# Recurrent gate attention and two expert layers on one core: chunk 1's gate rows made apart, its loads put ahead, and the decay tables built by another engine

## The chip, the cores and the metric

One NeuronCore of a Trainium2 chip runs the whole program. The metric is the device time of one execution in microseconds (us). Engines are named as in the profile: PE is TensorE (PEld its weight loads), DVE is VectorE, ACT is ScalarE, POOL is GpSimd, SP is SyncE; SPq and ACTq rows are the DMA issues of those engines.

## What is computed

Three stages follow each other. The change lies in the first, a gated recurrence over 768 steps for 4 batches of 8 heads:

```python
for t in range(S):
    m_new = np.maximum(f_gate[:, :, t] + m, i_gate[:, :, t])
    f_stab = np.exp(f_gate[:, :, t] + m - m_new)
    i_stab = np.exp(i_gate[:, :, t] - m_new)
    C = f_stab * C + i_stab * outer(v_t, k_t)
    n = f_stab * n + i_stab * k_t
    y[:, :, t] = sigmoid(o_gate_t) * (C @ q_t) / max(abs(n . q_t), 1.0)
```

Its 3072 output rows of 320 numbers go through a layer of 8 experts (one expert per row, by argmax), and then through a gated layer of width 1536.

## The kernel before

The recurrence is computed in 6 chunks of 128 steps (`c`), each of 4 units, one per batch (`b`). A unit holds 8 heads in 3 groups (`g`) of 3, 3 and 2. For each group PE makes a decay exponent `p_d` from two tables, `lb[b]` and `gb[b]` (`scores`, L921), and the scores `p_s` from `kq[b]` and `qd[b]` (L924); ACT takes the exponential of `p_d` (`exps`, L541); DVE multiplies the two (`probs`, L708); PE multiplies by the values (`values`, L947), by the carried state (`carried`, L934), and updates the state (`update`, L969). POOL copies the values `v1` (L458) and scales the keys `ks` (L463) that `values` and `update` read, and scales the old state (L475). One unit behind, PE transposes the result (`transposes`, L980) and makes the router's logits (L987). A bank `p_t` is shared by those transposes and by the gate tables that `other_tables` writes.

The decay tables `gb[b]` (128 x 8 heads x 128) and `lb[b]` (128 x 128) have a constant part and four data rows. The constant part is built once per batch: `gb[0]`, `lb[0]` by DVE (L872, L873), `gb[3]`, `lb[3]` by ACT in eight instructions (L594, L595), and 1 and 2 copied from 3 by POOL (L502, L503). The data rows change with each chunk: `load_src` (L168) and `load_cum` (L176), two small DMAs each, copy them from the tensor `rows`. `rows` is made by DVE from the gates: `maxima` runs the scans, and `gate_rows` (L676 to L687) writes the rows in three parts, for columns 0 to 128 (chunk 0) at once, and for columns 128 to 768 (chunks 1 to 5) one part in each of the units 0, 1 and 2 of chunk 0. `rows_ready` counts two for each range, so it is 4 when the third part is written. `gate_exps` (ACT) and `other_tables` (PE) turn the same gates into the factors `tab` and `dec_rows` for chunks 1 to 5 in the last two units of chunk 0; DVE makes `ends` for it (`chunk_ends`, L700) and copies the result out of `p_t` (L729, L730; `tab_copied`).

The order of the work is written out by hand: each engine has its own program, and semaphores tie them. SP issues, in this order, the gates, the four parts of `o` (3.9 MB in all), and for each batch `kv`, `kq`, three `qd`, `cum` and `src`; then it waits for `rows_ready` to be 4 and goes into a loop over chunks (`load_chunk`): `src`, `kq`, `qd` for each batch, each after the scores that read the old ones. ACT issues `kv` of the next chunk (`load`) and, from chunk 1 on, `cum` of the next chunk (`load_gate`). In chunk 0 it issues them for batches 0, 1 and 2 in unit 2, after a wait for `rows_ready` 4, and for batch 3 in unit 3. Ahead of its first unit PE runs matmuls on the identity (`warm`, L906), and six more before the first scores of units 1 to 3 of chunk 0.

Of the kernel before, what the change touches and what calls it, by code (L numbers as in the profile page):

```python
# [6 lines left out]
P = 128  # L7
# [27 lines left out]
O_PARTS = (slice(0, 5), slice(5, 11), slice(11, 18), slice(18, NU))  # L35
# [113 lines left out]
def load_qk(eng, keep, kq_d, c, b):  # L149

    unit = kq_d[bass.ds(c * B + b, 1), :, :].rearrange("u r n -> r (u n)").rearrange("r (g t) -> r g t", t=P)
    eng.dma_start(keep.kq[b][:], unit).then_inc(keep.qk_in[b], 16)
    for j in range(SG):
        ng, rows = len(range(j, H, SG)), slice(j * DH, (j + 1) * DH)
        eng.dma_start(keep.qd[b][rows, j * NG:j * NG + ng, :], unit[rows, NG:NG + ng, :]).then_inc(keep.qk_in[b], 16)
# [24 lines left out]
def attention(nc, keep, ig_d, fg_d, o_d, wr_d, kq_d, kv_d, xs_d, w1_d, w2_d):  # L180

    with ExitStack() as stack:
# [37 lines left out]
        xt = m.sb("xt", [P, KF + 1, P])  # L220
        slot = Slot(nc, keep.wt_at, 0)
# [81 lines left out]
        GB_PARTS = (2, 2, 2, H + 1)  # L303
# [24 lines left out]
        def _(sp):  # L328
# [13 lines left out]
            for n, us in enumerate(O_PARTS):  # L342
                sp.dma_start(keep.x_all[:, us.start + 1:us.stop + 1, 0:DM], o_d[:, us.start:us.stop, :]).then_inc(o_in[n], 16)
            load_kv(sp, keep, kv_d, 0, 0)
            sp.wait_ge(q_cleared[0], 1)
            load_qk(sp, keep, kq_d, 0, 0)
            sp.wait_ge(gb_ready[0], GB_PARTS[0])
            sp.wait_ge(rows_ready, 2)
            load_cum(sp, keep, 0, 0)
            load_src(sp, keep, 0, 0)  # L350
            for b in range(1, B):
# [3 lines left out]
                for n in (range(1, B) if b == B - 1 else (b,)):  # L355
                    sp.wait_ge(gb_ready[n], GB_PARTS[n])
# [5 lines left out]
            sp.wait_ge(rows_ready, 4)  # L362
            with sp.Fori(1, NC - 2) as c:
                load_chunk(c)
# [6 lines left out]
        def _(pool):  # L371
# [60 lines left out]

            def route_tables():
# [17 lines left out]
            def chunk(c, highs=False):  # L451
                first_chunk = isinstance(c, int) and c == 0
                for b in range(B):
# [14 lines left out]
                    if first_chunk:  # L468
                        pool.sem_inc(old_done, 1)
                        if b == 0:  # L470
                            route_tables()
# [28 lines left out]
            pool.wait_ge(gb_ready[3], GB_PARTS[3])  # L500
            for b in (1, 2):
                nc.gpsimd.tensor_copy(gb[b][:], gb[3][:].bitcast(F32)).then_inc(gb_ready[b], 1)  # L502
                nc.gpsimd.tensor_copy(keep.lb[b][:], key_of[:]).then_inc(gb_ready[b], 1)  # L503
# [18 lines left out]
        def _(act):  # L522
# [44 lines left out]
            def gate_exps(n, cols):  # L567

                act.wait_ge(wlog_ready, n + 1)
                nc.scalar.activation(wlog[:, cols], wlog[:, cols], ACT.Exp).then_inc(exp_tab, 1)  # L570
                act.wait_ge(rows_ready, 2 * n + 1)
# [1265 lines left out]
```

## Time and profile before

| | |
|---|---|
| median of 3 runs | 898.35 us (898.23 to 899.74) |
| the profiled execution's own time | 892.49 us |
| its span | 890.9 us |
| PE busy | 850.7 us (95%) |
| DVE busy | 390.0 us (44%) |
| ACT busy | 279.9 us (31%) |
| POOL busy | 308.8 us (35%) |
| mean granted TensorE clock | 0.98 |

The profiled execution's time is its span and 1.6 us around it. It lies 5.9 us under the median of the runs that were timed; what comes out of the trace is a difference, and that difference is put against the median. In views of the order of time a row is: start in us, duration in us, engine, line, operation, output<-input and shape, count, and in square brackets the idle time before it and what ended it. A row with a count above 1 merges neighbours, and its duration runs from the first one's start to the last one's end.

### The profile page before, as it was taken

The numbers are of one execution on the slowest core, as the hardware profiler recorded it, in microseconds if no ns is written. First come the engines' busy times: TensorE is split into PE (matmuls) and PEld (weight loads), VectorE is DVE, ScalarE is ACT, GpSimd is POOL, SyncE is SP. The second block draws the span as 40 slices with busy tenths as digits, with TensorE's granted clock in tenths as the row PEclk, the third lists the DMA queues.
The fourth block names the chain that finished last, engine by engine and source line by source line (L and its number), as shares of the span: only waits on it lengthen the run. The fifth ranks groups of instructions, "written<-read, shape, count | busy, mean of one in ns | idle before, by whom it ended". The sixth has DMA issues, their size and how long they took to land.

```text
span 890.9 us, 16530 instructions
## 1 busy us (share of the span) xinstructions
PE 850.7 (95%) x4993; PEld 755.0 (85%) x4994; DVE 390.0 (44%) x790; ACT 279.9 (31%) x593; POOL 308.8 (35%) x302
## 2 busy tenths in 40 slices
PE   5979999977999999999998999999999999999996
PEld 4969888866898998998997888888888888888885
DVE  6758888886423223332234652322323232232222
ACT  6224444440323323323324432222222222222221
POOL 7313345533788888887010101101101101100101
PEclk8979999997999999999999999999999999999998
DMA  8345589707666666368211001000000000000000
GB/s 290 86 127 165 151 225 276 208 36 236 192 206 185 185 181 191 80 214 173 54 63 40 24 1 36 30 4 32 30 9 27 29 19 17 29 0 1 30 1 29
DMA packets 39167, 87.08 MB, mean 98 GB/s; under 512 B 6504, under 2 KB 24280, under 8 KB 38616
## 3 DMA queue, kind: packets, MB, share of 16 engines
q1 hardware_dynamic: 23688, 38.80, 15.4%
q0 software_dynamic: 11344, 40.30, 14.9%
q10 hardware_dynamic: 4096, 7.51, 2.8%
q8 instruction: 20, 0.33, 0.1%
q14 instruction: 19, 0.16, 0.1%
HBM read 69.84 MB, written 16.34 MB: 97 GB/s over the span
## 4 chain that ended last, share of the span: by engine, by line
PE 74%; DVE 1%; issue 1%; POOL 0%; ACT 0%; DMA 0%; POOLq 0%; SPq 0%; ACTq 0%; DVEq 0%
PE bank L1660 29%; PE bank L1602 11%; PE bank L1674 5%; PE bank L1676 5%; PE bank L1675 5%; PE bank L1619 4%; PE bank L1621 4%; PE bank L1620 4%; PE bank L1611 3%; PE bank L1603 2%; PE bank L1591 1%; PE bank L1647 1%; POOL out L1240 0%; PE bank L1702 0%; DMA ys_sorted<-ey 0%
## 5 line engine op out<-in xcount | busy, mean ns | idle before, releaser
L1660 PE MATMUL bank<-wt 128*128 (+1 forms) x1152 | 274.9, 391 | 1.8 <-DVE eh L1552 1.1
L1660 PEld LDWEIGHTS bank<-wt 128*128 128x128 f32 x1152 | 213.3, 188 | 43.6 <-DVE eh L1552 1.5
L1552 DVE TENSOR_TENSOR eh<-bank,sg 128x512 f32<-128x512 f32 x72 | 49.8, 691 | 214.9 <-PE bank L1660 193.2
L1602 PE MATMUL bank<-wt,exh 128*128 (+1 forms) x310 | 94.7, 403 | 1.5 <-DVE exl L1493 1.4
L1234 POOL TENSOR_TENSOR yg<-yg,order 128x384 f32<-128x384 f32 x24 | 20.4, 869 | 217.1 <-DMA yg<-ys_sorted 216.9
L135 POOL TENSOR_TENSOR wt<-raw,wt 128x2048 f32 (+2 forms) x21 | 89.0, 4239 | 5.0 <-POOL wt L127 3.7
L1674 PE MATMUL bank<-wt,ehh 128*128 128x320 f32 x288 | 90.0, 312 | 0.6 <-DVE ehl L1554 0.6
L1391 ACT CAST ehh<-eh 128x512 fp32r<-128x512 f32 x72 | 44.6, 620 | 142.9 <-DVE eh L1552 142.9
L1676 PE MATMUL bank<-wt,ehl 128*128 128x320 f32 x288 | 89.0, 309 | 0.0
L1675 PE MATMUL bank<-wt,ehh 128*128 128x320 f32 x288 | 88.9, 309 | 0.0
L1509 DVE TENSOR_TENSOR ehl<-bank,ehh 128x512 fp32r<-128x512 f32 x62 | 39.9, 686 | 109.4 <-ACT ehh L1354 109.4
L1388 ACT ACTIVATE sg<-bank 128x512 f32<-128x512 f32 x72 | 43.1, 598 | 139.9 <-PE bank L1660 139.9
L1619 PE MATMUL bank<-wt,ehh 128*128 x248 | 79.1, 319 | 1.8 <-DVE ehl L1509 1.8
L1240 POOL DMA_INDIRECT out<-ey,order x12 | 11.9, 988 | 193.8 <-ACT ey L1378 192.0
L1621 PE MATMUL bank<-wt,ehl 128*128 x248 | 76.6, 309 | 0.0
L1620 PE MATMUL bank<-wt,ehh 128*128 x248 | 76.5, 309 | 0.0
L1554 DVE TENSOR_TENSOR ehl<-eh,ehh 128x512 fp32r<-128x512 f32 x72 | 49.9, 693 | 49.3 <-ACT ehh L1391 49.3
L1602 PEld LDWEIGHTS bank<-wt,exh 128*128 128x128 f32 x310 | 56.7, 191 | 12.3 <-issue 2.1
L541 ACT ACTIVATE wgt<-p_d 128x384 f32<-128x384 f32 (+1 forms) x72 | 32.7, 455 | 83.0 <-PE p_d L921 42.4
L1674 PEld LDWEIGHTS bank<-wt,ehh 128*128 128x128 f32 x288 | 54.1, 188 | 3.0 <-ACT ehh L1391 0.8
L1675 PEld LDWEIGHTS bank<-wt,ehh 128*128 128x128 f32 x288 | 54.1, 188 | 2.2
L947 PE MATMUL p_y<-v,prb 128*128 128x41 f32 x384 | 52.5, 276 | 3.6 <-DVE prb L708 3.3
(260 smaller groups left out, 1408.5 us busy)
## 6 DMA issues: line engine op xcount, KB each, us to landing
raw<-in_w POOLq DMA_DIRECT2D x7, 1280.0 KB, 11.4
kq<-in_kq SPq DMA_DIRECT2D x24, 360.0 KB
raw<-in_w POOLq DMA_DIRECT2D x7, 1024.0 KB, 6.9
kv<-in_kv ACTq DMA_DIRECT2D x20, 320.0 KB, 3.8
yg<-ys_sorted SPq DMA_DIRECT2D x24, 192.0 KB, 2.9
wt<-in_w POOLq DMA_DIRECT2D x16, 256.0 KB, 4.0
xin<-xs_sorted SPq DMA_DIRECT2D x21, 192.0 KB, 3.1
ys_sorted<-ey SPq DMA_DIRECT2D x21, 192.0 KB, 1.9
```

The lines of the kernel that those rows point to most:

```text
L135: nc.gpsimd.tensor_tensor(dst, raw, high.bitcast(F32), ALU.subtract).then_inc(keep.w_ready, 1)
L947: last = nc.tensor.matmul(intra[:, h, :], prb[j][:, hh, :], v1[b][:, h, :], start=True, stop=True)
L1552: nc.vector.tensor_tensor(gt[f % 2], p_v[:], sg[f % 2][:], ALU.mult).then_inc(gt_done, 1)
L1554: nc.vector.tensor_tensor(ghl[f % 2], gt[f % 2], ghh[f % 2].bitcast(F32), ALU.subtract).then_inc(ghl_done, 1)
L1602: nc.tensor.matmul(p_h[n][:], lhs, wt[:, bass.ds(at + (col + n * HW), HW)], start=(i == 0), stop=False)
L1619: nc.tensor.matmul(p_y, hh[:, f, :], wt[:, bass.ds(at + (L2HI + f * DM), DM)], start=(f == 0), stop=False)
L1620: nc.tensor.matmul(p_y, hh[:, f, :], wt[:, bass.ds(at + (L2LO + f * DM), DM)], start=False, stop=False)
L1621: last = nc.tensor.matmul(p_y, hl[:, f, :], wt[:, bass.ds(at + (L2HI + f * DM), DM)], start=False, stop=(f == FB - 1))
L1660: last = nc.tensor.matmul(to[:], w, x, start=(i == 0), stop=(i == len(pairs) - 1))
L1674: nc.tensor.matmul(p_o[b], ghh[f % 2][:, tok], oh[:, f, :], start=(f == 0), stop=False)
L1675: nc.tensor.matmul(p_o[b], ghh[f % 2][:, tok], ol[:, f, :], start=False, stop=False)
L1676: last = nc.tensor.matmul(p_o[b], ghl[f % 2][:, tok], oh[:, f, :], start=False, stop=(f == GB - 1))
```

## The change

1. `gate_rows` is split in three ranges instead of two: 0 to 128, 128 to 256 (chunk 1), made by DVE right after `maxima(P, S)` ahead of the first `probs`, and 256 to 768 (four chunks) in the units of chunk 0 as before. `rows_ready` reaches 4 with chunk 1's rows and 6 with all.
2. SP loads chunk 1's `kq`, `qd`, `cum` and `src` of each batch in a piece of its own, behind the loads of chunk 0; the loop over chunks starts at 2. ACT no longer issues `cum` in chunk 0.
3. Chunk 0's first loads: `kq` of batch 0 no longer behind its `kv`; `src` ahead of `cum`, then `kv`; the three `qd` of batch 0 issued by ACT.
4. `gb[b]` and `lb[b]` of 1, 2 and 3 are built by POOL, each by one two-input addition and one cast (`decay_rows_of`); that of batch 3 in chunk 0 behind the first `ks`, ahead of `route_tables`. `lb[0]` is made by ACT. ACT's eight instructions for `gb[3]` go, with the table load ahead of them; a one-column sigmoid (`spare`) draws the sigmoid's table in early.
5. `lowb` and `allb` (L769, L770) are made in unit 2 of chunk 0 instead of unit 0; `o` is cut in 5, 7, 7, 5 instead of 5, 6, 7, 6; 36 warm matmuls at the start instead of 28.

```diff
@@ SP @@
+            load_qk(sp, keep, kq_d, 0, 0, (0,))
+            sp.wait_ge(lb0_ready, 1)
+            sp.wait_ge(rows_ready, 2)
+            load_src(sp, keep, 0, 0)
+            sp.wait_ge(gb_ready[0], GB_PARTS[0])
+            load_cum(sp, keep, 0, 0)
             load_kv(sp, keep, kv_d, 0, 0)
-            sp.wait_ge(q_cleared[0], 1)
-            load_qk(sp, keep, kq_d, 0, 0)
-            sp.wait_ge(gb_ready[0], GB_PARTS[0])
-            sp.wait_ge(rows_ready, 2)
-            load_cum(sp, keep, 0, 0)
-            load_src(sp, keep, 0, 0)
...
-            sp.wait_ge(rows_ready, 4)
-            with sp.Fori(1, NC - 2) as c:
+            for b in range(B):
+                sp.wait_ge(scores_done, (B + b) * NG + NG)
+                sp.wait_ge(inter_done, B + (b + 1))
+                load_qk(sp, keep, kq_d, 1, b)
+                if b == 0:
+                    sp.wait_ge(rows_ready, 4)
+                load_cum(sp, keep, 1, b)
+                load_src(sp, keep, 1, b)
+            sp.wait_ge(rows_ready, 6)
+            with sp.Fori(2, NC - 2) as c:
@@ POOL @@
+            def decay_rows_of(b):
+                nc.gpsimd.tensor_tensor(gb[b][:], late_of[:].to_broadcast([P, H, P]), head_of[:].to_broadcast([P, H, P]), ALU.add)\
+                    .then_inc(gb_ready[b], 1)
+                nc.gpsimd.tensor_copy(keep.lb[b][:], key_of[:]).then_inc(gb_ready[b], 1)
...
                         if b == 0:
+                            decay_rows_of(3)
                             route_tables()
...
-            pool.wait_ge(gb_ready[3], GB_PARTS[3])
             for b in (1, 2):
-                nc.gpsimd.tensor_copy(gb[b][:], gb[3][:].bitcast(F32)).then_inc(gb_ready[b], 1)
-                nc.gpsimd.tensor_copy(keep.lb[b][:], key_of[:]).then_inc(gb_ready[b], 1)
+                decay_rows_of(b)
@@ ACT @@
+            act.wait_ge(q_cleared[0], 1)
+            load_qk(act, keep, kq_d, 0, 0, range(1, 1 + SG))
             act.wait_ge(decay_made, 14)
-            for h in range(H):
-                nc.scalar.activation(gb[3][:, h, :], late_of[:, 0, :], ACT.Identity, bias=head_of[:, h, :]).then_inc(gb_ready[3], 1)
-            nc.scalar.copy(keep.lb[3][:], key_of[:]).then_inc(gb_ready[3], 1)
+            nc.scalar.activation(spare[:], key_of[:, 0:1], ACT.Sigmoid)
+            nc.scalar.copy(keep.lb[0][:], key_of[:]).then_inc(lb0_ready, 1)
...
-                    elif b >= 2:
-                        if b == 2:
-                            act.wait_ge(rows_ready, 4)
-                        for n in ((0, 1, 2), (3,))[b - 2]:
-                            load_gate(c + 1, n)
@@ DVE @@
                 if first_chunk and b < B - 1:
-                    gate_rows(P, S, b)
-                if very_first:
+                    gate_rows(2 * P, S, b)
+                if first_chunk and b == 2:
                     dve.wait_ge(low_ready, 2)
...
             maxima(P, S)
+            for part in range(3):
+                gate_rows(P, 2 * P, part)
             seat_tables()
@@ PE @@
-            warm(p_y[:, 0:P], 28)
+            warm(p_y[:, 0:P], 36)
```

SP's issues behind the last loads of chunk 0. Before (`qd3`, `gb3`, `lb3` are tables of batch 3; `rows` is the tensor that `gate_rows` fills; names ending in 0 belong to batch 0 of chunk 1):

```order
L155 DMA qd3_57<-in_kq 40x256
L176 DMA gb3<-rows 1x8x128 [waits gb_ready3,gb_ready2,gb_ready1]
L176 DMA gb3<-rows 1x8x128
L168 DMA lb3<-rows 8x128 x2
L363 UNCONDITIONAL_BRANCH [waits rows_ready]
L363 ISA
L168 ISA [waits scores_done]
L168 DMA lb0<-rows 8x128
```

and of the changed kernel:

```order
L177 DMA gb3<-rows 1x8x128
L169 DMA lb3<-rows 8x128 x2
L153 DMA kq0_50<-in_kq 120x768 [waits inter_done,scores_done]
L156 DMA qd0_54<-in_kq 40x384 x2
L156 DMA qd0_54<-in_kq 40x256
L177 DMA gb0<-rows 1x8x128 [waits rows_ready]
L177 DMA gb0<-rows 1x8x128
L169 DMA lb0<-rows 8x128 x2
L153 DMA kq1_51<-in_kq 120x768 [waits inter_done,scores_done]
```

The wait for `rows_ready` stood ahead of all of chunk 1's loads and now, with a lower count to reach, stands behind chunk 1's first `kq` and `qd`.

POOL around the first scaled keys (`ks0`; `v10` is the value copy of unit 0, and `low_82` and `zrow` begin `route_tables`, behind which unit 1's value copy follows). Before:

```order
L504 MEMSET qd3_57 120x1152
L458 COPY v10<-kv0_58 128x8x40
L463 TENSOR_TENSOR ks0<-kv0_58,tab 128x320
L435 MEMSET low_82 128x128
L436 MEMSET zrow 128x384
```

and now:

```order
L519 MEMSET qd3_57 120x1152
L474 COPY v10<-kv0_58 128x8x40 [waits intra_done,cst_ready,kv_in0]
L479 TENSOR_TENSOR ks0<-kv0_58,tab 128x320 [waits upd_done,tab_copied]
L445 TENSOR_TENSOR gb3<-late_of_75,head_of_76 128x1024
L447 CAST lb3<-key_of_74 128x128
L451 MEMSET low_82 128x128
L452 MEMSET zrow 128x384
```

Two instructions, one of them of 1024 columns, now stand ahead of `route_tables` and of unit 1's value copy.

## Rows read from the trace of the kernel before

**Rows 1.** The page's chain that ended last, by engine:

```profile
PE 74%; DVE 1%; issue 1%; POOL 0%; ACT 0%; DMA 0%; POOLq 0%; SPq 0%; ACTq 0%; DVEq 0%
```

**Rows 2.** Busy time by stretch: start:end, length, PE, PEld, DVE, ACT, POOL, clock, DMA share, GB/s

```profile
12.00:14.00 2.00, 1.80 (x17) 1.61 (x15) 1.97 (x3) 2.00 (x2) 2.00 (x3) 1.00 0.99 403
...
18.85:22.50 3.65, 3.65 (x8) 1.97 (x8) 0.63 (x2) 1.37 (x4) 0.00 (x0) 0.50 0.92 230
...
24.60:47.80 23.20, 23.20 (x176) 21.00 (x174) 18.44 (x44) 7.12 (x17) 5.56 (x19) 1.00 0.26 70
...
50.00:51.31 1.31, 1.31 (x8) 1.16 (x7) 0.00 (x0) 0.00 (x0) 0.00 (x0) 0.55 0.05 9
51.31:55.71 4.40, 0.00 (x1) 0.00 (x1) 1.79 (x5) 0.38 (x1) 0.23 (x1) 0.50 0.47 129
55.71:60.30 4.59, 4.59 (x13) 3.53 (x14) 2.28 (x7) 1.74 (x4) 3.03 (x5) 0.50 0.41 118
```

**Rows 3.** PE in order of time, start and chunk boundary

```profile
5.60 8.20 PE L906 MATMUL p_y<-ident 128*128 128x128 f32 x56 [5.60 <-POOL ident L412]
18.85 0.66 PE L921 MATMUL p_d<-gb,lb 128*128 128x384 f32 x1 [5.04 <-DMA lb<-rows]
...
31.21 0.80 PE L947 MATMUL p_y<-v,prb 128*128 128x41 f32 x6
...
48.98 0.39 PE L1006 MATMUL p_t<-ends,spread 32*120 32x72 f32 x2 [0.34 <-DVE ends L700]
...
50.04 1.27 PE L947 MATMUL p_y<-v,prb 128*128 128x41 f32 x6
55.71 0.69 PE L921 MATMUL p_d<-gb,lb 128*128 128x384 f32 x1 [4.40 <-DMA qd<-in_kq]
...
61.05 0.88 PE L934 MATMUL p_i<-cst,kq 120*128 120x123 f32 x6
...
64.26 0.42 PE L921 MATMUL p_d<-gb,lb 128*128 128x384 f32 x1
...
67.36 0.88 PE L934 MATMUL p_i<-cst,kq 120*128 120x123 f32 x6
```

**Rows 4.** SP's DMA issues in order of time

```profile
11.09 1.37 SPq L168 DMA_DIRECT2D lb<-rows  x2
...
51.25 1.47 SPq L155 DMA_DIRECT2D qd<-in_kq  x3
```

**Rows 5.** The waits of SP's queue, 0 to 65 us: total, times, longest

```profile
SPq L363 <- DVE rows L687: 18.8, 1, 18.8
```

**Rows 6.** ACT in order of time: the exponential's table, and six DMA issues

```profile
16.00 1.28 ACT L541 ACT_TABLE_LOAD   x1
...
48.57 4.77 ACTq L176 DMA_DIRECT2D gb<-rows  x6
```

**Rows 7.** DVE in order of time: gate rows, two equal shapes, tables, ends

```profile
6.16 0.28 DVE L676 TENSOR_TENSOR src<-src,cum 32x128 f32<-32x128 f32 x1
...
11.29 1.00 DVE L664 TENSOR_TENSOR dec<-fg,mx 32x640 f32<-32x640 f32 x1
12.22 1.65 DVE L665 TENSOR_TENSOR src<-ig,mx 32x640 f32<-32x640 f32 x1
...
33.98 0.63 DVE L769 CAST lowb<-low 128x128 bf16<-128x128 f32 x1
...
48.56 0.27 DVE L700 TENSOR_TENSOR ends<-in_group,cum 32x72 f32<-32x72 f32 x1
```

**Rows 8.** POOL in order of time: table copies, and unit 1's value copy

```profile
11.58 1.61 POOL L502 CAST gb<-gb 128x1024 fp32r<-128x1024 f32 x1
...
17.01 0.29 POOL L503 CAST lb<-key_of 128x128 fp32r<-128x128 f32 x1
...
26.18 0.44 POOL L458 COPY v<-kv 128x320 f32<-128x320 f32 x1
```

**Rows 9.** The page's costliest groups: POOL's two-input operation of 2048 columns

```profile
L135 POOL TENSOR_TENSOR wt<-raw,wt 128x2048 f32 (+2 forms) x21 | 89.0, 4239 | 5.0 <-POOL wt L127 3.7
```

More of the change, by code:

```diff
@@ L34 @@
 O_FIRST = (RAW - 2 * F2) // DM
-O_PARTS = (slice(0, 5), slice(5, 11), slice(11, 18), slice(18, NU))
+O_PARTS = (slice(0, 5), slice(5, 12), slice(12, 19), slice(19, NU))
 PADS = 2 * B + 3
@@ L146, in first_low_part, with load_qk @@
     nc.vector.tensor_tensor(low, raw, high.bitcast(F32), ALU.subtract).then_inc(keep.w_ready, 1)
-def load_qk(eng, keep, kq_d, c, b):
+def load_qk(eng, keep, kq_d, c, b, parts=range(1 + SG)):
     unit = kq_d[bass.ds(c * B + b, 1), :, :].rearrange("u r n -> r (u n)").rearrange("r (g t) -> r g t", t=P)
-    eng.dma_start(keep.kq[b][:], unit).then_inc(keep.qk_in[b], 16)
-    for j in range(SG):
+    if 0 in parts:
+        eng.dma_start(keep.kq[b][:], unit).then_inc(keep.qk_in[b], 16)
+    for j in (n - 1 for n in parts if n):
         ng, rows = len(range(j, H, SG)), slice(j * DH, (j + 1) * DH)
@@ L220, in attention @@
         xt = m.sb("xt", [P, KF + 1, P])
+        spare = m.sb("spare", [P, 1])
         slot = Slot(nc, keep.wt_at, 0)
@@ L302, in attention @@
         gb_ready = [m.sem(f"gb_ready{b}") for b in range(B)]
-        GB_PARTS = (2, 2, 2, H + 1)
+        GB_PARTS = (1, 2, 2, 2)
+        lb0_ready = m.sem("lb0_ready")
         sig_ready = m.sem("sig_ready")
@@ L354, in _ @@
                 load_qk(sp, keep, kq_d, 0, b)
-                for n in (range(1, B) if b == B - 1 else (b,)):
-                    sp.wait_ge(gb_ready[n], GB_PARTS[n])
+                sp.wait_ge(gb_ready[b], GB_PARTS[b])
                 load_cum(sp, keep, 0, b)
@@ L567, in gate_exps @@
             def gate_exps(n, cols):
-                act.wait_ge(wlog_ready, n + 1)
+                act.wait_ge(wlog_ready, 2 * n + 1)
                 nc.scalar.activation(wlog[:, cols], wlog[:, cols], ACT.Exp).then_inc(exp_tab, 1)
-                act.wait_ge(rows_ready, 2 * n + 1)
+                act.wait_ge(rows_ready, 4 * n + 1)
                 nc.scalar.activation(cum[:, cols], cum[:, cols], ACT.Exp).then_inc(exp_tab, 1)
@@ L610, in chunk @@
                         load_gate(c + 1, b)
-                    elif b >= 2:
-                        if b == 2:
-                            act.wait_ge(rows_ready, 4)
-                        for n in ((0, 1, 2), (3,))[b - 2]:
-                            load_gate(c + 1, n)
             chunk(0, 0)
+            act.wait_ge(rows_ready, 5)
             with act.Fori(0, (NC - 2) // 2) as i:
@@ L872, in _ @@
             nc.vector.tensor_tensor(gb[0][:], late_of[:].to_broadcast([P, H, P]), head_of[:].to_broadcast([P, H, P]), ALU.add).then_inc(gb_ready[0], 1)
-            nc.vector.tensor_tensor(keep.lb[0][:], key_of[:], key_of[:], ALU.max).then_inc(gb_ready[0], 1)
             maxima(P, S)
+            for part in range(3):
+                gate_rows(P, 2 * P, part)
             seat_tables()
@@ L916, in scores @@
                         pe.wait_ge(gb_ready[b], GB_PARTS[b])
+                        if b == 0:
+                            pe.wait_ge(lb0_ready, 1)
                     pe.wait_ge(qk_in[b], c * 64 + 64)
```

## The prediction

> **What bounds the kernel.** I read the chain that ended last first: PE makes up 74% of it and no other engine over 1% [rows 1]. The kernel is TensorE's program; only where PE stands still, or runs at the lower of its two clock levels, is there anything to gain. So next PE in order of time over the stretch that the change touches, the first 68 us [rows 3]. The reader is to see two holes. At the start PE ends its warm matmuls at 13.80 and stands until 18.85, when `lb` of chunk 0 lands. At the border of chunks 0 and 1 it stands for 4.40 us, until 55.71, for a `qd` of chunk 1. Between the holes it is full: from 24.6 to 47.8 it is busy 23.20 of 23.20 us at clock 1.00 [rows 2], so nothing done there by DVE, ACT or POOL costs anything while it stays ahead of PE. Third, the clock [rows 2]: 0.50 (1.2 GHz) in 18.85 to 22.50; 0.55 on average already in 50.00 to 51.31, so it fell before the second hole opened, behind the stretch of small table transposes; 0.50 through the hole and until 60.30.
>
> What made the second hole: SP stood 18.8 us for the last gate row of DVE [rows 5], which is made in unit 2, and only then began chunk 1's loads; the last `qd` of batch 0 was issued by 52.72 [rows 4], and PE started 3.0 us later. ACT had the same wait, and then six issues from 48.57 to 53.34 [rows 6], with the exponential of chunk 0's last group behind them on its queue. Both causes have to go for the hole to close, and the change takes both: chunk 1's rows are made alone, SP loads `cum` too, ACT issues none in chunk 0.
>
> **The sum, part by part.**
>
> *The hole at the border.* After its chunk 0 issues, SP goes straight to chunk 1 in the thirties; one batch takes kq, three qd, and four row issues, about 5 us (0.4 + 1.5 [rows 4], and two pairs of 1.4). Batch 0 is asked for 15 us before PE wants it; batch 3 can be issued only after its own scores at about 48 and is wanted three units later, at 6.3 us each (one `carried` to the next, 61.05 to 67.36 [rows 3]). ACT is free when the last group of chunk 0 comes. I take the whole idle time: **-4.4 us**. What is late next is DVE's copy of the tables out of `p_t`, which PE waits for ahead of its transposes; it waited behind ACT's late exponential, and follows `ends` within 2 us once that is gone, about when PE gets there. Nothing taken.
>
> *The clock there.* Six matmuls of L947 took 1.27 at the lower level, 0.80 at the upper [rows 3]: 0.5 us. The stretch from first scores to `carried` took 61.05 - 55.71 = 5.34, and 67.36 - 64.26 = 3.10 a unit later: 2.2 us. Together 2.7 us now. With the hole closed the small transposes are still there, and the clock fell before the hole; so I let it fall again, and stay down as long as it did at the start once PE worked, 3.65 us [rows 2]. At the ratio 5.34/3.10 = 1.72 that costs 3.65 x (1 - 1/1.72) = 1.5 us. Change **-1.2 us**; bounds 0 (down as long as now) and -2.7 (it never falls).
>
> *The wait for `ends`.* PE waits 0.34 for L700 [rows 3], and on DVE `lowb` and `allb` now stand ahead of it: 0.63 [rows 7] and about 0.1. Against it stand two gate rows of 512 instead of 640 columns, by the sizes a fifth shorter: 0.3 in all. **+0.4 us**.
>
> *The start.* `lb` landed last, and the DMA engines were full: 403 GB/s in 12 to 14 [rows 2]. `kv` of batch 0 (128 x 640 x 4 bytes, 0.33 MB) now stands behind the rows instead of ahead: 0.8 us at that rate. Bounds: 0, if the landing hangs on something else; 1.5, the time by which the last row issue moves up, since the qd issues leave SP and `kv` goes behind. I take **-0.8 us**: first scores at 18.05. ACT's exponential table is loaded by 17.28 [rows 6] even if nothing there moves, so the dropped table load, the eight dropped instructions, the early sigmoid, the new cut of `o` and three more issues on ACT come to 0; if that cover went, each 1 us of later sigmoids past 0.8 us would be 1 us. Eight more warm matmuls at 8.20/28 = 0.29 us [rows 3] end at 16.1 at the latest, 2 us before the scores: 0 too. I let the clock be as before in the start.
>
> *DVE's new rows.* Six operations of 0.28 [rows 7], with gaps 1.9 us, between 16.2 and the seat tables. They end at 18.7 with those; the first `probs` can start at about 20.0 (20.8 before, less 0.8). Cost 0, cover 1.3 us.
>
> *POOL.* No trace row shows the addition that builds `gb`. From 2048 columns in 4.24 us [rows 9] I take 2.1 us; bounds 1.6, the cast of the same 1024 columns [rows 8], and 3.4, that estimate stretched as L665 was against L664 (1.65 to 1.00, equal shapes [rows 7]). Two of them replace two casts: +1.0 on the way to unit 0's value copy, which ended at 18.7 and is read at about 23.8. The third, with a cast of 0.29 [rows 8], adds 2.4 ahead of unit 1's value copy: 26.18 + 2.4 - 0.8 = 27.8, done 28.2. PE reads it at 31.21 - 0.8 = 30.4 [rows 3]. Cost 0, cover 2.2 us. The waits for `lb0_ready` and `rows_ready` 2 hold back what stands behind them on SP (rows, `kv`, all of unit 1), but not past 9.5, where SP stood before too.
>
> But the trace shows DVE and POOL in each other's way: L665 took 1.65 while POOL's cast ran from 11.58 to 13.19, and the equal L664 took 1.00 [rows 7, 8]. As a mechanism of this kernel: if an addition on POOL and a two-input operation on DVE never overlap, POOL's first (12.3 to 14.4) pushes L665 back, and its second (17.7 to 19.8) stands ahead of the six new rows. Then DVE reaches the first `probs` at 22.5, not 18.7; the product is there at 23.1, PE wants it at 23.8; and unit 1's value copy slips to about 29.8, against 30.4. Still covered, by 0.7 and 0.6 us. The Trainium skill has this as a rule that speaks against the change: its page "SBUF — State Buffer", section "SBUF: two separate sides", calls the port pair that VectorE and GpSimd share an exclusive lock that is held for a whole instruction, the other engine fully blocked. By that rule the start gains no more than 0.8 + 0.7 us even if the clock were kind; without it, up to 2.3.
>
> Sum: -4.4 - 1.2 + 0.4 - 0.8 = **-6.0 us**. Against the profiled execution's own 892.49 that is 886.5; against the median 898.35 it is **892.4 us**. The 5.9 us between those two I can't explain from one trace; I assume that it is outside these 68 us.
>
> **The rivals.** About 0.2% (1.8 us) is what a measurement of this kernel can tell from no change.
>
> *The clock is kinder.* It doesn't fall at the border (-1.5 more), and comes back sooner at the start, where PE's idle gap shrinks from 5.0 to some 2 us (-0.7 more): sum -8.2, 890.2 us. For it: it fell only 1.2 us before the hole. Against: the same transposes, and the wait for `ends` grows. Chance 0.23.
>
> *A new wait takes part of it.* The start gives nothing (0 instead of -0.8), the clock costs what it did (0 instead of -1.2), and one of the thin covers breaks for 1 us (`p_t`'s copy, or unit 1's values): -4.4 + 0.4 + 1 = -3.0, 895.3 us. For it: covers of 0.6 us from one execution. Chance 0.19.
>
> *The loads were not the limit.* Chunk 1's transfers land late however early they are issued, or another wait of like length stands behind. Then -0.8 and +0.4: about 898 us. Against: the DMA engines are busy 26% from 24.6 to 47.8 [rows 2]. Chance 0.04.
>
> *GpSimd becomes the bound, and it is slower.* Place: unit 0 and 1. If each addition takes 3.4 us, DVE's rows and first `probs` slip by 2.6 more, the first `tab` and `ks` with them, and the third addition another 1.3: values of unit 0 are 1.9 late, of unit 1 some 3 more, and each gap brings the clock down for 1.5 to 2. That is +8.5 against -6.0: about +2.5, 900.9 us. It decides where unit 1's value copy comes over 6 us after PE wants it, or over 3 with two falls of the clock. Against: a cover of 0.6 even with the two engines exclusive. Chance 0.04.
>
> **How the numbers follow.** The forecast keeps 0.50. Its range, from the bounds of clock and start, is 890.2 to 894.4; the kinder clock reaches to 889, the new wait to 896. Range 889.0 to 896.0, which leaves out the last two rivals and some of the tails. Faster by over 0.2%: the first three cases, 0.92; within: 0.04; slower: 0.04.
>
> **What would show it.** In the changed profile: first scores near 18.0, ended by a row's landing; no PE idle time over 0.5 us between chunk 0 and 1; SP's chunk 1 issues in the thirties; ACT's last exponential of chunk 0 at about 47; `carried` of chunk 1 near 55 instead of 61.05; the granted clock low for 3 to 4 us around 50 to 54. On POOL three additions of 2.1 us, possibly drawn out to 3 or more beside DVE. It is wrong if PE waits for `v`, `prb` or `p_t`'s copy for over 1 us in chunk 0, or if the clock stays low for over 5 us after the border.

## The result, and the profile after

| | before | after |
|---|---|---|
| median of 20 executions each | 894.15 us (891.97 to 906.12) | 891.48 us (883.68 to 908.60) |
| ratio | | 0.992, 95% interval 0.989 to 0.995 |
| the profiled execution's own time | 892.49 us | 902.78 us |

The ratio leaves out executions that took over 1.5% more than the fastest of their kernel, four of the changed one and one of before; over all twenty the means are 896.5 and 891.4 us.

The kernel is faster, and its median lies inside the range, but the medians moved by 2.7 us where 6.0 were forecast, and the spread is the larger news: nine of the twenty executions took 883.7 to 887.1 us, all below the fastest of before, and the other eleven 890.2 to 908.6. The profiled one is of those, 10.3 us above the profiled one of before. PE of the changed kernel in order of time shows that the border did what was forecast of it, and that something else took it back:

```profile
5.60 10.13 PE L919 MATMUL p_y<-ident 128*128 128x128 f32 x72 [5.60 <-POOL ident L422]
18.43 0.42 PE L936 MATMUL p_d<-gb,lb 128*128 128x384 f32 x1 [2.70 <-DMA gb<-rows]
...
53.10 0.39 PE L1021 MATMUL p_t<-ends,spread 32*120 32x72 f32 x2 [0.25 <-DVE ends L712]
55.60 0.67 PE L936 MATMUL p_d<-gb,lb 128*128 128x384 f32 x1
61.13 0.88 PE L949 MATMUL p_i<-cst,kq 120*128 120x123 f32 x6
...
238.22 0.63 PE L1634 MATMUL bank<-wt,ehh 128*128 x1 [9.22 <-issue]
```

Against [rows 3] the reader is to see: the first scores at 18.43 and no longer 18.85; no bracket, so no wait, at 55.60, where 4.40 us of hole stood; and yet `carried` of chunk 1 at 61.13, as late as before (61.05). The clock says why, by stretch (columns as in [rows 2]):

```profile
18.43:19.50 1.07, 1.07 (x4) 0.80 (x5) 0.97 (x4) 0.67 (x2) 1.07 (x3) 1.00 0.75 185
20.00:33.00 13.00, 13.00 (x55) 11.75 (x54) 4.28 (x12) 1.31 (x5) 8.27 (x24) 0.50 0.68 181
34.00:53.00 19.00, 18.85 (x145) 16.84 (x144) 16.18 (x42) 6.62 (x16) 0.81 (x1) 1.00 0.40 111
54.00:60.50 6.50, 6.50 (x24) 5.18 (x23) 3.38 (x11) 1.81 (x4) 3.00 (x5) 0.50 0.21 58
```

At the start the clock was at its upper level when PE began, fell, and stayed at the lower one (1.2 GHz) until about 33 with PE busy throughout; behind the border, where no hole was, it fell again, from 53.8 to 60.7.

The last row of PE's view is 170 us behind everything the change touches: a hole of 9.22 us in the expert stage. "Issue" there means that the profile names no releaser. PE's next matmuls read `ehh` and `ehl`; VectorE (first fence) is late with `ehl`, and GpSimd (second fence) tells why:

```profile
225.63 1.93 DVE L1479 TENSOR_TENSOR moved<-moved,pos_all 128x24 f32<-128x24 f32 x1
...
228.06 4.29 DVE L1500 TENSOR_SCALAR chosen_gate<-chosen_gate 128x24 f32<-128x24 f32 x1
...
232.96 3.85 DVE L1504 TENSOR_TENSOR pay<-sum_exp,chosen_gate 128x24 f32<-128x24 f32 x1
236.73 1.27 DVE L1524 TENSOR_TENSOR ehl<-bank,ehh 128x512 fp32r<-128x512 f32 x2
```

```profile
225.62 1.90 POOL L127 CAST wt<-raw 128x2048 f32 x1 [2.54 <-DMA raw<-in_w]
227.80 4.51 POOL L135 TENSOR_TENSOR wt<-raw,wt 128x2048 f32 x1 [0.28 <-POOL wt L127]
232.26 2.18 POOL L98 DMA_DIRECT2D raw<-in_w  x3
234.43 2.33 POOL L127 CAST wt<-raw 128x2560 f32 x1
```

Three operations on 24 columns, 0.18 us each in the kernel before, end within 0.1 us of one of GpSimd's: L1479 with the cast (227.56 and 227.52), L1500 with the subtraction (232.35 and 232.31), L1504 with the second cast (236.81 and 236.76), having begun beside the DMA issues ahead of it. So VectorE was stopped by GpSimd, and it was 9.4 us later at `ehl` than in the kernel before, counted from the mark `id` below. The rule of the Trainium skill that the prediction weighed for the start ("SBUF — State Buffer", "SBUF: two separate sides": of a GpSimd operation and a VectorE one that has two inputs in SBUF or runs in a two-port mode, whichever begins first keeps the shared ports for its whole instruction) fits the first two, in a place where I did not apply it: L1479 began 0.01 us behind the cast, L1500 0.26 us behind the subtraction. The third goes further: L1504 began 1.47 us ahead of the second cast, beside the DMA issues, and ended with that cast all the same.

To compare profiles, the program is cut at five marks: `s0`, PE's first scores; `ends`, its last table matmul; `s1`, the first scores of chunk 1; `c1`, its `carried`; `id`, GpSimd's select of `identf` at the head of the expert stage; and the end of the span. Every number is a difference of two starts (us):

| kernel | s0 | s0 to ends | ends to s1 | s1 to c1 | c1 to id | id to end |
|---|---|---|---|---|---|---|
| before | 18.85 | 30.1 | 6.7 | 5.3 | 151.2 | 678.6 |
| before_look2 | 18.95 | 35.9 | 6.6 | 5.2 | 151.2 | 678.3 |
| after | 18.43 | 34.7 | 2.5 | 5.5 | 151.4 | 688.7 |
| after_again | 18.19 | 29.8 | 1.7 | 3.1 | 151.3 | 679.1 |
| after_third | 18.13 | 29.1 | 2.5 | 5.5 | 151.3 | 685.2 |
| filled | 19.86 | 28.6 | 1.7 | 3.1 | 151.4 | 691.0 |
| start_only | 18.71 | 28.9 | 6.5 | 6.0 | 162.7 | 690.0 |
| border_only | 18.85 | 35.9 | 1.7 | 3.1 | 151.5 | 678.5 |
| border_held | 18.76 | 30.1 | 1.7 | 3.1 | 150.8 | 677.4 |
| act_cum | 18.82 | 29.6 | 4.2 | 4.7 | 150.9 | 678.4 |
| qk_ahead | 18.90 | 30.6 | 5.0 | 4.8 | 151.1 | 678.4 |
| before_warmed14 | 19.21 | 30.4 | 6.7 | 3.1 | 151.4 | 680.2 |
| held | 18.46 | 28.9 | 1.7 | 4.7 | 151.3 | 678.4 |
| held_again | 18.49 | 28.9 | 2.3 | 6.0 | 156.0 | 680.2 |
| bridge | 18.22 | 28.9 | 1.7 | 3.1 | 151.3 | 678.4 |

Three things vary from execution to execution: the length of the low clock at the start (s0 to ends), the same at the border (ends to s1 and s1 to c1, and c1 to id where it lasts beyond c1, as in `held_again` and `start_only`), and the expert stage (id to end). From ends to c1 before takes 12.1 us; the changed kernel 4.7 with the clock up, 8.0 with it down.

### The profile page after: what moved, and what is told of

It is laid out like the page before. It is cut to its first block, busy times and chain, and to the rows that moved or that the text cites. A ratio compares the mean times of both kernels' runs of the same rounds, so it can differ in the third digit from the quotient of the medians.

```text
span 901.2 us, 16509 instructions
## 1 busy us (share of the span) xinstructions
PE 859.1 (95%) x5009; PEld 763.7 (85%) x5010; DVE 401.6 (45%) x795; ACT 276.3 (31%) x585; POOL 311.2 (35%) x304
## 4 chain that ended last, share of the span: by engine, by line
PE 73%; issue 2%; DVE 1%; ACT 0%; POOL 0%; DMA 0%; POOLq 0%; SPq 0%; ACTq 0%; DVEq 0%
PE bank L1675 29%; PE bank L1617 11%; PE bank L1689 5%; PE bank L1691 5%; PE bank L1690 5%; PE bank L1634 4%; PE bank L1636 4%; PE bank L1635 4%; PE bank L1626 3%; PE bank L1618 2%; PE bank L1606 1%; PE bank L1662 1%; POOL out L1255 0%; PE bank L1717 0%; DMA ys_sorted<-ey 0%
## 5 line engine op out<-in xcount | busy, mean ns | idle before, releaser
L1634 PEld LDWEIGHTS bank<-wt,ehh 128*128 128x128 f32 x248 | 47.2, 190 | 11.5 <-issue 11.5
L1689 PEld LDWEIGHTS bank<-wt,ehh 128*128 128x128 f32 x288 | 54.1, 188 | 3.0 <-ACT ehh L1406 0.8
```

Of the source, the lines that this page charges most:

```text
L1634: nc.tensor.matmul(p_y, hh[:, f, :], wt[:, bass.ds(at + (L2HI + f * DM), DM)], start=(f == 0), stop=False)
L1689: nc.tensor.matmul(p_o[b], ghh[f % 2][:, tok], oh[:, f, :], start=(f == 0), stop=False)
```

## The experiments

Each ran beside the kernel before on the same chip; a ratio is to that kernel's executions there, formed as above, with the 95% interval.

**The same kernel again, each half alone, and a longer warm-up.** `after_again` is the change unaltered.

> The changed kernel once more, to see how its times spread and what a second profile shows of the clock. Theory 1 (the hole at the border is closed for good, and what varies from run to run is how long TensorE's granted clock stays at the lower level, above all after the first scores): no idle time over 0.5 us at the border in any profile; in a run of the fastest group, near 884.5 us, the mean clock is 0.99 or more and the clock is back within 4 us of the first scores; in a run near 892.5 it is 0.98 and the clock stays low for some 14 us behind the first scores, as in the first profile of the changed kernel (19.5 to 33.5 us). Rival (the extra time of the 892 group lies in the expert layers, not near the change): the start looks the same in both groups.

Median 885.95 us (883.99 to 907.43, 6 executions), ratio 0.989 (0.984 to 0.993). The profiled one took 884.73: low clock for 3.4 us at the start, none at the border, and in the expert stage one short stop, L1504 at 1.90 us.

`border_only` takes the border part alone (rows of chunk 1 apart, all of its loads by SP):

```diff
-            sp.wait_ge(rows_ready, 4)
-            with sp.Fori(1, NC - 2) as c:
+            for b in range(B):
...
+                load_cum(sp, keep, 1, b)
+                load_src(sp, keep, 1, b)
...
-                    gate_rows(P, S, b)
+                    gate_rows(2 * P, S, b)
```

> The kernel before with the border's part of the change alone (chunk 1's rows apart, SP's loads ahead, no cum issues on ScalarE in chunk 0); the start as before. Theory 1: idle time at the border goes from 4.4 us to under 0.5, the clock there is low for 7 instead of 10 us: 5 to 6 us faster than before, and the start's clock as before (low until about 22.7), so fewer slow starts than the full change. Rival (the start's part does the work): under 2 us faster.

Median 890.97 us (884.94 to 904.23, 12), ratio 0.992 (0.988 to 0.995). No hole and no low clock at the border; but 17.1 us of low clock at the start, 35.9 us to `ends`.

`start_only` is the change with that border part undone:

```diff
-            for b in range(B):
...
-                load_cum(sp, keep, 1, b)
+            sp.wait_ge(rows_ready, 4)
+            with sp.Fori(1, NC - 2) as c:
...
-            for part in range(3):
-                gate_rows(P, 2 * P, part)
```

> The changed kernel with the border's part undone: SP and ScalarE load chunk 1 as before, the gate rows in two ranges as before. Theory 1: the hole of 4.4 us is back; first scores at 18.4; between 0.8 us faster and, where the clock falls into the first scores and stays low for 14 us, 4 us slower than before. Rival (the start's part does the work): 4 us or more faster.

Median 898.50 us (890.57 to 914.36, 13), ratio 1.001 (0.998 to 1.005). Its profiled execution, 914.36, has the hole of 4.6 us at the border, the low clock from 49.2 to 83.3, and a hole of 9.3 us in the expert stage.

`filled` is the change with a longer warm-up:

```diff
-            warm(p_y[:, 0:P], 36)
+            warm(p_y[:, 0:P], 54)
```

> The changed kernel with 54 warm matmuls instead of 36, which by 0.145 us each fill TensorE's gap of 2.7 us up to the first scores. Theory 1: the clock no longer falls behind the first scores; the start is worth 1 to 6 us against the changed kernel, depending on its run, so the median moves toward the fastest group, 884.5 us or a little under. Rival (the long low stretch comes from what TensorE does after the scores, small matmuls, and not from the gap): the clock falls between 19 and 23 us all the same and the median is as for the changed kernel.

Median 896.52 us (884.26 to 901.13, and one execution of 2199 that the ratio leaves out), ratio 0.994 (0.990 to 0.999). The warm matmuls ended at 20.1 and made the first scores 1.4 us late; the clock then stayed up until 187 us; and the expert stage had its hole again, 9.2 us, at 897.16 us in all. So the upper group can't be the clock at the start alone.

**GpSimd waits for the row scales.** `held` is the change with one wait in `split`:

```diff
                 pool.wait_ge(keep.raw_in[j], turn * 48 + 48)
+                if late:
+                    pool.wait_ge(pay_ready, 1)
                 for n in range(3):
```

> The changed kernel, with one wait more: GpSimd begins its first weight split of the expert stage (the cast and subtraction of 2048 columns, 1.90 + 4.51 us) only when VectorE has made its row scales. Theory: the slow half of the changed kernel's times (892 to 899 us, against 884 to 887) is the hole of 9.2 us in which VectorE's 128x24 operations stand beside that split (1.93, 4.29 and 3.85 us in place of 0.18), with the low clock behind it. Then the hole is gone in every execution: those operations at 0.2 to 0.5 us, the fast runs within 883.5 to 888 us with only the low clock at the start and at the border (3 to 20 us of half clock, at up to 0.4 us lost for each) left to spread them, median about 885.5, 8 to 12 us under the kernel before. GpSimd's split starts up to 10 us later than in the fastest run and must not stop TensorE, since it did as well at 229 us in the kernel before. Rival (the clock alone makes the two groups): the times still lie in two groups, a good part at 892 us and above. Rival (the split has no slack): a new wait of TensorE for the second expert's weights behind 240 us, and the median no better than 889.

Median 885.09 us (881.92 to 893.78, 6), ratio 0.990 (0.985 to 0.994). GpSimd in its profile (PE has no hole behind it):

```profile
220.04 1.90 POOL L127 CAST wt<-raw 128x2048 f32 x1 [3.79 <-DVE pay L1506]
222.22 4.58 POOL L135 TENSOR_TENSOR wt<-raw,wt 128x2048 f32 x1 [0.28 <-POOL wt L127]
```

> The changed kernel itself, beside the same kernel with the wait for the row scales. Theory (each execution draws whether GpSimd's first weight split meets VectorE's 128x24 operations, by when the weights land): its times lie in two groups again, 884 to 887 us and 892 to 895 us, with a quarter to a half of them in the upper one. Rival (the groups belong to the chip or the day, not to that meeting): on this chip it has one group, the same as the kernel with the wait.

Beside `held_again`, on the same chip, the change as it is took 883.7 to 886.9 us in eight executions and 893.3 to 898.8 in four: ratio 0.991 (0.988 to 0.994). The profiled one, 893.3, has a hole of 5.20 us at 228.27.

> The changed kernel with the wait for the row scales, a second time, on the same chip as the changed kernel. Theory: no execution with the hole of 9.2 us, so all but one in six within 882 to 888 us; what lies above comes from long stretches at the lower clock (3.4 to 34 us of them have been seen), whose cost is at most half their length. Rival (the wait does nothing, the six executions of the first try were lucky): the share above 891 us is the same as in the changed kernel, a quarter to a half.

Five at 881.5 to 887.1 and one at 893.37, ratio 0.991 (0.989 to 0.994). The one at 893.37 is the profiled one, and it has no hole; its clock was low for 17.1 us:

```profile
48.00:66.00 18.00, 18.00 (x71) 15.51 (x70) 8.05 (x20) 3.70 (x9) 4.88 (x8) 0.53 0.26 74
```

Four kernels with the wait (two below) took over 890 us in 2 of 24 executions, the change without it in 16 of 38, and `filled`, without it, in 8 of 11. So the hole makes most of the upper group, and a long low clock the rest. Of the first eleven over 890 us, three at 892.7 to 892.8 had a mean granted clock of 0.978 to 0.980, like the two with the wait (893.8 and 893.4, both 0.979), so the clock alone can explain them. Those at 892.9, 893.4 and 894.9 took longer at 0.982 to 0.984 than any execution with the wait at that clock (891.4 at most), and four took more than any with the wait.

> The kernel before with the wait for the row scales alone. Theory: the kernel before meets the split seldom, since its two groups (about 893 and 898 us) differ by the length of the low clock at the start and the border, so the wait changes little: median 892 to 895, both groups or the lower one, and the distance to the changed kernel with the wait stays 7 to 9 us. Rival (the upper group of the kernel before is the same hole): no execution above 895 us, and the median 892.5.

The kernel before with the same wait: 892.90 us, ratio 1.001 (0.998 to 1.004), and both groups still there, 891.8 to 893.0 and 898.2 to 899.2. The theory held, and the profiles show why. Measured from `id`, the weights let GpSimd begin 15.6 to 17.2 us later in nine profiles, of before and of kernels that leave ACT its loads and the start as it was; VectorE's row scales are done at 14.4 to 15.0. In the six profiles of the change, its halves and `filled`, without the wait, GpSimd begins at 13.1 to 13.6, in front of that end unless PE ran at the upper clock ahead of it, which brings the row scales to 13.4; of the two profiles of that kind `border_only` just escapes (scales at 13.4, GpSimd at 13.5), and `after_again` has its one short stop. The slowest transfer of those weights took 13.7 to 15.3 us from issue to landing in those nine, and 10.8 to 11.6 in the eleven others, those with the wait included. Why stays open: both halves of the change have the short one, and what they share is that DMA issues moved between ACT and SP in the first 60 us, 150 us earlier.

**The two causes at the border.** `act_cum` is `border_only` with `cum` left to ACT:

```diff
-                load_cum(sp, keep, 1, b)
...
+                        for n in ((0, 1, 2), (3,))[b - 2]:
+                            load_gate(c + 1, n)
```

> The kernel before with chunk 1's gate rows made apart and SyncE's loads of q, k and the key rows for chunk 1 ahead, but the eight small loads of the query-side rows left with ScalarE, six of them in one go behind unit 2 and two behind unit 3. Theory (both waits end together, so each alone keeps the hole): the issues hold ScalarE for 3.7 us again, the exponentials and so the copy of the table come late, and of the 4.4 us hole at the border 2 to 4 are left; median 893 to 897, 1 to 4 us under the kernel before. Rival (only SyncE's wait for the rows counted): no hole at the border, first group of chunk 1's scores without a gap, as in the kernel with the whole border part (884.9 to 893, median 891).

Median 894.60 us (888.23 to 908.47, 12), ratio 0.998 (0.996 to 1.001). ACT in its profile:

```profile
46.59 4.72 ACTq L176 DMA_DIRECT2D gb<-rows  x6
51.42 0.38 ACT L548 ACTIVATE wgt<-p_d 128x256 f32<-128x256 f32 x1 [5.08 <-issue]
```

SP's loads were there; the exponential of chunk 0's last group stood behind six issues, and of the 5.1 us between `ends` and s1 that the whole border part takes away, 2.5 were left.

`qk_ahead` is before with only chunk 1's first `kq` and `qd` issued ahead of SP's wait for the rows:

```diff
-            sp.wait_ge(rows_ready, 4)
-            with sp.Fori(1, NC - 2) as c:
+            for b in range(B):
...
+                load_qk(sp, keep, kq_d, 1, b)
+                if b == 0:
+                    sp.wait_ge(rows_ready, 4)
+                load_src(sp, keep, 1, b)
+            with sp.Fori(2, NC - 2) as c:
```

> The kernel before with one thing changed: SyncE issues chunk 1's first q and k ahead of its wait for the rows; the rows are still made with chunks 1 to 7 in one go by 51 us, and the query-side rows are still loaded by ScalarE. Theory (the q and k landed last at the border by little, rows and the query-side loads stand right behind them): the hole of 4.4 us shrinks by 0.3 to 1.5 us, and its releaser becomes the key rows or the query-side rows; median 0 to 2 us under the kernel before. Rival (q and k were all of it): the hole goes as with the whole border part, 6 to 7 us.

Median 897.51 us (889.83 to 903.50, 12), ratio 1.002 (0.998 to 1.006); ends to s1 is 5.0 instead of 6.7, and PE's wait of 3.19 us there is now ended by `gb<-rows`. In the times neither part of it can be told from the kernel before, although ends to c1 took 8.9 us in the profile of `act_cum` and 9.8 in that of `qk_ahead`, against 12.1. The two profiled executions (888.2 and 890.4) are among the shortest of their twelve; most of the others took 894 to 908 us at a mean clock of 0.980 or less. Why their clock is lower is not shown.

**The clock.** `held_filled` is `held` with 46 warm matmuls, and `bridge` is that with `ends` made ahead of `lowb` and `allb`, at the end of DVE's unit 2:

```diff
-                if first_chunk and b == B - 1:
-                    chunk_ends()
...
                 if first_chunk and b == 2:
+                    chunk_ends()
                     dve.wait_ge(low_ready, 2)
```

> The same wait, and 46 warming matmuls in place of 36, so that they last until 18.2 to 18.5 us, where the first scores begin (54 lasted until 20.1 and made those 1.4 us late; 36 end at 15.2 to 15.7). Theory of the clock (it falls at the start because TensorE idles for 2.7 to 3 us ahead of the first scores, and it comes back after 3 to 17 us as it happens): no low stretch at the start, first scores at 18.2 to 18.8, median 883.5 to 885, no run above 888. Rival (the small matmuls themselves bring the clock down): the low stretch behind 19 us is still there in the profile and the times are those of the kernel with the wait alone.

Median 886.22 us (884.18 to 889.51, 6), ratio 0.990 (0.986 to 0.993). First scores at 18.35 and the clock up from there to 48, and then low for 6.8 us at the border, though no hole was there.

> The changed kernel with the wait for the row scales and 46 warming matmuls, and with VectorE's product `ends` made ahead of two copies of 128x128 that nothing waits for yet, so that TensorE's last wait before the border (0.24 us) goes. Theory A (that small wait lets the clock fall behind it: it fell 0.6 to 1.8 us behind it in three of the profiles): no low stretch at 48 to 61 us, and no run above 887 us; median about 884. Theory B (the clock falls there by what else TensorE does, the small matmuls of the unit before, and the wait has no part in it): the wait is gone, the low stretch of 3 to 7 us is still there in the profile, times 884 to 889.5 as without it.

Median 885.45 us (883.19 to 888.41, 6), ratio 0.992 (0.991 to 0.994). The wait for `ends` is gone, and no low clock follows in its profile; but `after_again` and `filled` have the wait of 0.25 us and no low clock behind it either, and the times are those of `held_filled`. Between A and B this decides nothing.

`before_warmed` puts 30 warm matmuls into the hole of before, `before_warmed14` 14:

```diff
+                if isinstance(c, int) and c == 1 and b == 0 and g == 0:
+                    pe.wait_ge(exps_done, n + 1)
+                    warm(p_d[j][:, 0, :], 30)
```

> The kernel before with 30 warming matmuls in TensorE's hole at the border and nothing else: the loads and with them the hole of 4.4 us stay where they are, and only the idle time is filled. Theory (the hole costs its own 4.4 us, and behind it the clock falls, for 10.2 us in the profiles of before, which costs 2.7 to 5 us more; the border part of the change takes both): no low stretch between 50 and 66 us, first scores of chunk 1 still at 55 to 56 us; median 888.5 to 891, 2.5 to 4.5 us under the kernel before, and the upper group at 898 us gone or thinned. Rival (the small matmuls behind the border bring the clock down whatever stands in the hole, as it fell in the changed kernel without a hole): the low stretch is there still, and the times are those of before.

897.35 us (893.78 to 902.29, 12), ratio 1.005 (1.002 to 1.008), my own mistake of size: they took 9.21 us and made s1 4.2 us late.

> The kernel before with 14 warming matmuls in the hole at the border, not 30: 30 took 9.21 us (0.26 us each at full clock, twice that at the low one) and made the first scores 4.2 us late; 14 take 3.7 us at full clock and up to 7.4 at the low one. Theory (the hole costs, beside itself, 2.7 us by the clock): with the clock at full speed behind the hole, first scores of chunk 1 at 55 to 57 us and the times 888.5 to 891 in the lower group, 2 to 3 us under before's; where the low clock begins ahead of the hole, as with 30 of them (48 us), up to 2 us of that is lost again. Rival (filling gives nothing back): lower group at 892 to 893.5 as in the kernel before.

892.83 us (891.48 to 897.83, 12), ratio 0.997 (0.995 to 0.999). Here PE is busy through the hole, in which the clock came back:

```profile
51.48:54.80 3.32, 3.32 (x18) 3.32 (x19) 0.21 (x1) 0.38 (x1) 0.00 (x0) 0.54 0.60 152
55.00:64.00 9.00, 8.95 (x66) 7.79 (x64) 6.94 (x18) 2.85 (x7) 3.26 (x5) 1.00 0.60 155
```

s1 to c1 took 3.1 instead of 5.3: filling the idle time alone gives back the 2.2 us of low clock behind it. Only 0.5 of that reached the times' lower group (891.5 to 893.5 against 891.8 to 894.2, by their medians). In the profile 1.6 us are lost behind `id`, where this execution has a low stretch of 3.4 us at 481 that the one of before lacks. The extra matmuls need not be the cause: `border_only`, `bridge` and `held_again` have no such matmuls, and the same stretch (at 471 to 482) and the same 1.5 us. The theory's 888.5 to 891 us was missed, and where the other part of the 2.2 went in the unprofiled executions is not known. Only one of the twelve lies in the upper group, against 11 of 22 of before; the edit stands behind the low clock that makes this group, so this may be chance.

**The 5.9 us between the profile of before and its median.** Three more profiled executions of the kernel before.

> The kernel before, profiled again for the time by which its median stood above its profiled execution. Theory: where it takes 892 to 893.5 us, the clock is low for 25 to 31 us in all, 10.2 of it at the border; where it takes 897 to 900, the low stretch at the start or at the border is 10 to 17 us longer, and VectorE's 128x24 operations of the expert stage have their 0.18 us. Rival: it is the hole of the expert stage.

> As the first look at the kernel before: 892 to 893.5 us with 25 to 31 us of low clock, or 897 to 900 us with 10 to 17 us more of it at the start or at the border; rival, the hole of the expert stage.

> As the first look at the kernel before: 892 to 893.5 us with 25 to 31 us of low clock, or 897 to 900 us with 10 to 17 us more of it at the start or at the border; rival, the hole of the expert stage.

They took 893.58, 897.83 and 897.45 us. The first is the profiled execution again (6.8 us of low clock at the start). The other two have 17.1 us of it, and no stop in the expert stage. The start of before_look2, by stretch:

```profile
19.00:35.50 16.50, 16.50 (x64) 14.12 (x64) 3.41 (x8) 2.24 (x6) 5.88 (x21) 0.51 0.47 121
36.00:54.00 18.00, 18.00 (x137) 16.10 (x137) 16.25 (x39) 6.24 (x15) 1.08 (x1) 1.00 0.16 42
```

From s0 to `ends` is 35.9 us there against 30.1: 5.8 us, the whole gap.

**What the start part is worth.** `border_held` is `border_only` with the wait.

> The border part alone with the wait for the row scales: beside the kernel with the whole change and the same wait (881.5 to 887 us in ten of twelve executions) it gives the worth of the start part without the hole of the expert stage. Theory (the start part is worth 0.4 to 0.7 us by the first scores, 18.85 against 18.2 to 18.5, and up to 3 more where it keeps the clock up at the start): fastest runs 884.5 to 886, median 886 to 889, in two groups by the length of the low stretch at the start (3 to 7 or 17 us). Rival (the start part is worth nothing): the same times as the whole change with the wait, fastest 882 to 884, median 885 to 886.

Median 885.43 us (883.36 to 894.09, 11), ratio 0.990 (0.987 to 0.993). The whole change with the wait had 0.990 and 0.991. The theory's times (884.5 at the least, 886 to 889 in the median) were missed, and by the median the start part, beside the border part, can't be told from nothing. The share of long executions may differ: 4 of 11 took over 890 us here (mean clock 0.976 to 0.982), and 2 of 24 with the whole change and the wait. Its profile has no hole, and nothing at the border but the work:

```profile
48.87 0.39 PE L1012 MATMUL p_t<-ends,spread 32*120 32x72 f32 x2
50.52 0.42 PE L927 MATMUL p_d<-gb,lb 128*128 128x384 f32 x1
53.61 0.57 PE L940 MATMUL p_i<-cst,kq 120*128 120x123 f32 x3
```

## Why the prediction was wrong, step by step

That the median, 891.5, lies near the 892.4 of the forecast is luck: the kernel before took 894.15 in twenty executions and not the 898.35 of the first three, and the change took off 2.7 and not 6.0.

*The hole at the border, -4.4:* right, mechanism and size. No wait stands at s1 in any kernel with the whole border part, SP issued chunk 1's first `kq` at 29.80, and `act_cum` and `qk_ahead` show that both causes had to go.

*The clock there, -1.2:* the term that failed in size. I had the cost in the kernel before right (2.7; `before_warmed14` gives back 2.2 of it behind s1), but took the stretch that would be left as a constant, 3.65 us, read off one execution, where it was only the part behind the first scores of a low stretch of 6.8 us (16.0 to 22.8). It is not a constant: with the border part in, ends to c1 took 4.7 us in `after_again`, `border_only`, `border_held`, `filled` and `bridge`, 6.4 in `held`, 8.0 in `after`, `after_third` and `held_filled`, and 8.3 in `held_again`, where the low stretch cost 4.7 us more behind c1. Up to c1 the term is therefore anything from +0.6 to -2.9, in half of the ten near the "kinder clock", and once +5.3 in all. Where the clock stayed up at the border, the border part gave 12.07 - 4.74 = 7.3 us; `border_held` has its fastest seven at 883.4 to 886.3, against 891.8 to 894.2 for the lower group of before, some 8 us.

*The wait for `ends`, +0.4:* it became shorter, 0.25 for 0.34; two copies ahead of it took 0.40, not 0.73. Small.

*The start, -0.8:* the first scores came at 18.43, 18.19 and 18.13 instead of 18.05, which is -0.4 to -0.7. "I let the clock be as before in the start" put a term at nothing that moved: from s0 to ends the change took 28.9 to 29.1 us where the clock stayed up at the start (`held`, `held_again`, `after_third`, and `start_only` too), 29.8 in `after_again` and 34.7 in `after`, against 30.1. Little of this is left at c1: in five of the seven profiles whose clock stayed up at the start it fell at the border, and `carried` of chunk 1 began at 53.7 in `held` and at 53.6 in `border_held`. ACT's cover went as well: its exponential table was loaded by 18.60 instead of 17.28, 0.25 us before the first `p_d` was done.

*DVE's new rows and POOL:* the exclusive engines were seen. L677 took 2.51 us for 0.81 to 1.00 of work and L688 1.80 for 0.28, each ending 0.1 to 0.7 behind one of GpSimd's additions; the rows ended at 20.48 instead of 18.7. GpSimd in `after`:

```profile
11.45 2.45 POOL L445 TENSOR_TENSOR gb<-late_of,head_of 128x1024 fp32r<-128x1024 f32 x1
...
15.69 2.93 POOL L445 TENSOR_TENSOR gb<-late_of,head_of 128x1024 fp32r<-128x1024 f32 x1
...
22.92 1.90 POOL L445 TENSOR_TENSOR gb<-late_of,head_of 128x1024 fp32r<-128x1024 f32 x1
```

Alone it takes 1.90, near the 2.1 assumed. The first `probs` at 21.03 still reached PE in time, under its ten warm matmuls. Costing it at nothing was right, with a thinner cover than I wrote for the undisturbed case.

*"I assume that it is outside these 68 us":* wrong. In both profiles of the kernel before near 898 us it was the low clock at the start, 17.1 us of it instead of 6.8, inside them. Had I asked how long a low stretch can be, and not only what it costs, both this and the second term would have been seen as one question.

*What the sum lacked:* the expert stage. The weights land some 3 us nearer to `id` in the changed kernel, GpSimd's first split then meets the row scales, and that cost 6.8 and 10.3 us in two of its three profiles. That, more than the clock, is where the medians lost the gain: the 24 executions with the wait have a median of 885.5, 8 us under that of the kernel before, and the change is worth that where the meeting doesn't occur, and the prediction's mechanism list had no place for it. The rivals: the kinder clock (-8.2) is what the good executions are; no wait of the kind that the "new wait" names appeared in chunk 0. Its -3.0 is near the -2.7 of the medians, but by another mechanism.

With the wait for the row scales the change keeps its gain in 22 of 24 executions; that one line is the version to keep, `held`.

## What to carry to other kernels

Before a median is forecast from one profile, ask what in it is drawn anew in each execution; here the clock's low stretches and one meeting of two engines were worth 5 to 10 us, more than the edit. When a profiled execution lies off the median, profile again until an execution of each group has been seen. A change that alters the time of transfers can put two engines that stop each other side by side, far from where it was made: look at every short operation of VectorE on the critical path, and at what GpSimd starts as soon as its data land; a wait that costs nothing keeps them apart.

## What was not expected of the hardware

- PE's clock stayed at its lower level for 3.4, 6.8, 10.2, 13.7, 17.1 or 34.1 us (summed from views by stretches of 1 us), while PE was busy without a pause in several of them: 13.00 of 13.00 us in `after`, 18.00 of 18.00 in `held_again` (the 34.1 us, in `start_only`, have the hole of 4.6 us in them). It also fell behind a busy stretch without a hole: at 48.1 in `held_filled`, where PE's last wait, of 0.24 us, had ended at 47.4.
- Three 128x24 operations on VectorE took 1.93, 4.29 and 3.85 us in place of 0.18 beside casts, a subtraction and DMA issues of GpSimd. A reduction between them (L1499) kept its 0.34, and the operations that read PSUM their usual time.
- The slowest of three equal weight transfers, issued at the same point of the program, took 10.8 to 11.6 us or 13.7 to 15.3, by kernel and never between. What decides it stays open.
